# Loops over chunks and tiles written out, and another order of VectorE's work in the first unit of each chunk

**Profiler page.** One profiled execution on the slowest core, in us unless ns is written; L12 is line 12 of the kernel. 1 busy time (PEld: TensorE's weight loads), 2 busy tenths in 40 slices (PEclk: granted clock), 3 DMA queues, 4 the chain that ended last, 5 costly groups with the idle time before them and its releaser, 6 DMA issues.

```text
span 1098.3 us, 25728 instructions
## 1 busy us (share of the span) xinstructions
PE 1037.5 (94%) x10168; PEld 892.6 (81%) x10168; DVE 670.6 (61%) x1726; ACT 510.3 (46%) x1127; POOL 22.3 (2%) x54
## 2 busy tenths in 40 slices
PE   3776999999999999999999999999999999999996
PEld 3665778888878887888788888898999999998995
DVE  5897998788778778887886354333333333333332
ACT  3674665555555565565555444333332333333321
POOL 3310000000000000000000000000000000000000
PEclk9999999999999999999999999999999999999998
DMA  4521111211111111112110430102002020010100
GB/s 158 188 90 37 38 37 44 63 49 51 49 59 47 38 55 51 37 38 66 38 38 16 173 115 0 58 1 58 1 1 58 1 58 1 21 37 0 29 0 29
DMA packets 63587, 52.91 MB, mean 48 GB/s; under 512 B 27120, under 2 KB 55920, under 8 KB 63472
## 3 DMA queue, kind: packets, MB, share of 16 engines
q1 hardware_dynamic: 63472, 51.32, 15.4%
HBM read 41.88 MB, written 9.44 MB: 47 GB/s over the span
## 4 chain that ended last, share of the span: by engine, by line
PE 80%; DVE 8%; ACT 6%; issue 3%; SPq 1%; DMA 1%; DVEq 0%; ACTq 0%
PE psum L767 24%; PE psum L769 23%; PE psum L768 23%; ACT rz L950 3%; PE psum L619 3%; PE psum L611 2%; PE psum L697 1%; PE psum L702 1%; DVE rd L1274 1%; SPq L441 1%; PE psum L709 1%; DVE state L1328 1%; DVE w_lo L1409 1%; PE psum L748 1%; DVE att L1306 1%
## 5 line engine op out<-in xcount | busy, mean ns | idle before, releaser
L925 ACT CAST g_hi<-g_full 128x512 fp32r<-128x512 f32 x168 | 104.1, 620 | 228.6 <-DVE g_full L1421 151.8
L767 PE MATMUL psum<-x_hi,w_hi 128*128 128x512 f32 x432 | 177.4, 411 | 5.4 <-DVE g_full L1421 2.7
L1471 DVE SCALAR_TENSOR_TENSOR g_full<-psum,g_full 128x512 f32<-128x512 f32 x96 | 66.4, 692 | 184.7 <-ACT g_full L1159 184.7
L1409 DVE TENSOR_TENSOR g_lo<-g_full,g_hi 128x512 fp32r<-128x512 f32 x168 | 115.8, 689 | 89.2 <-ACT g_hi L925 89.2
L769 PE MATMUL psum<-x_hi,w_lo 128*128 128x512 f32 x432 | 169.6, 393 | 0.0
L768 PE MATMUL psum<-x_lo,w_hi 128*128 128x512 f32 x432 | 169.2, 392 | 0.0
L1159 ACT ACTIVATE g_full<-psum 128x512 f32<-128x512 f32 x96 | 57.3, 597 | 194.8 <-PE psum L769 194.8
L767 PE MATMUL psum<-w_hi,g_hi 128*128 128x384 f32 x384 | 129.4, 337 | 0.7 <-DVE g_lo L1409 0.7
L769 PE MATMUL psum<-w_hi,g_lo 128*128 128x384 f32 x384 | 129.5, 337 | 0.0
L768 PE MATMUL psum<-w_lo,g_hi 128*128 128x384 f32 x384 | 129.0, 336 | 0.0
L950 ACT ACTIVATE rz<-rd,head_mask 96x256 f32<-96x256 f32 x220 | 99.9, 502 | 19.7 <-DVE rd L1274 19.4
(11 more groups left out here) (139 smaller groups left out, 1824.8 us busy)
## 6 DMA issues: line engine op xcount, KB each, us to landing
w_raw<-in_moe_w_out SPq DMA_DIRECT2D x7, 768.0 KB, 6.9
vt<-in_v SPq DMA_DIRECT2D x48, 96.0 KB
vn<-in_v SPq DMA_DIRECT2D x48, 96.0 KB, 4.2
x_scratch<-x_out SPq DMA_DIRECT2D x18, 256.0 KB, 2.4
x_in<-x_scratch SPq DMA_DIRECT2D x6, 768.0 KB, 4.5
out_y<-o_sb SPq DMA_DIRECT2D x24, 192.0 KB
rt<-in_r SPq DMA_DIRECT2D x44, 96.0 KB
kt<-in_k SPq DMA_DIRECT2D x44, 96.0 KB
```

The costliest lines, as they stand in the source:

```text
L767: mm(o, a_hi, b_hi, start=first, stop=False, skip_group_check=True)
L925: return nc.scalar.copy(hi, src).then_inc(ready, 1)
L1409: return tt(lo, src, hi.bitcast(F32), SUB).then_inc(ready, 1)
L1471: nc.vector.scalar_tensor_tensor(g_full[:, f % 2, :], psum[:, h_bank(f), :], 0.0, g_full[:, f % 2, :], op0=ALU.max, op1=MUL).then_inc(q_re ...
```

**Old kernel.**

- Time, median of 3: 1102.99 us
- Profiled execution: its time, its span: 1100.0 us, 1098.3 us
- TensorE matmul busy: 1037.5 us (94%)
- VectorE busy: 670.6 us (61%)
- ScalarE busy: 510.3 us (46%)
- TensorE busy from 303 to 406 us (one turn of the chunk loop): 100.47 of 103 us
- VectorE busy in the same stretch: 81.99 us
- TensorE busy in the first 100 us: 66.92 us
- Granted TensorE clock, mean: 0.99

**Computes.**

```python
for t in range(S):                                   # r, k, v, w: 4 x 8 x 768 x 48
    cur = einsum('bhd,bhe->bhde', u[None] * kt, vt)
    y[:, :, t] = einsum('bhd,bhde->bhe', rt, state + cur)
    state = wt[:, :, :, None] * state + einsum('bhd,bhe->bhde', kt, vt)

x = y as (batch * step) x (head * channel)           # 3072 x 384
x = (sigmoid(x @ w_gate) * (x @ w_val)) @ w_out      # d_ff 1536
h = x @ w_in                                         # d_ff 2048
out = (max(h, 0) * max(h, 0)) @ w_out2
```

**Modification.** The five kinds of `Fori` loops become Python loops, so each turn is in the program with constant numbers. In the first unit of a chunk ScalarE sets level 3 aside before it splits the gated tile, and VectorE does level 3 with level 2 in slot 1, the pair products' last one and the sums in slot 3 behind level 5, and the block products in slot 7. A wait for the sums stands in slot 4.

```diff
-            with sp.Fori(2, NC - 1) as c:
+            for c in range(2, NC - 1):
                 window(c, 0)
...
-            with sp.Fori(0, NC - 1) as t:
+            for t in range(0, NC - 1):
...
-            with pe.Fori(2, NC - 1) as c:
+            for c in range(2, NC - 1):
                 chunk(c, c - 1)
...
-            with pe.Fori(1, NC // 2) as t2:
+            for t2 in range(1, NC // 2):
                 tile(t2 * 2, 0)
                 tile(t2 * 2 + 1, 1)
...
                 feed(m, 0, 1)
                 take_kg(c * G, TR)
+                set_aside(c * G, 3)
                 feed(m, 0, 2)
-                set_aside(c * G, 3)
                 set_aside(c * G, 4)
...
-            with act.Fori(2, NC - 1) as c:
+            for c in range(2, NC - 1):
...
-            with act.Fori(1, NC // 2 - 1) as t2:
+            for t2 in range(1, NC // 2 - 1):
...
                 elif slot == 1:
                     if g == 0:
                         next_level(n, 2)
-                    ahead("rk3", "sums")
+                        next_level(n, 3)
+                    else:
+                        ahead("rk3", "sums")
                 elif slot == 2:
                     if g > 0:
                         next_level(n, 2)
                     feed_lo(m, FPU * g)
-                    ahead(*F_STEPS)
-                    next_level(n, 3)
-                    ahead(*G_STEPS)
+                    if g > 0:
+                        ahead(*F_STEPS)
+                        next_level(n, 3)
+                        ahead(*G_STEPS)
                 elif slot == 3:
                     next_level(n, 4)
                     next_level(n, 5)
+                    if g == 0:
+                        ahead("rk3", "sums")
                 elif slot == 4:
+                    if not (last and g == G - 1):
+                        dve.wait_ge(blk.sem, blk_after(n + 1, "sums"))
                     decay_state(n - 1, (g - 1) % G)
...
+                elif slot == 7 and g == 0:
+                    ahead(*F_STEPS, *G_STEPS)
                 elif slot == 8:
                     feed_lo(m, FPU * g + 2)
...
-            with dve.Fori(2, NC - 1) as c:
+            for c in range(2, NC - 1):
...
-            with dve.Fori(1, NC // 2 - 1) as t2:
+            for t2 in range(1, NC // 2 - 1):
```

**Outcome.** Change in run time: +2.4%.

The changed kernel took 1128.14 us (median of four runs, 1127.23 to 1129.84) against 1102.73 us for the kernel before: a ratio of 1.0237, 95% interval 1.0224 to 1.0249, so 25 us slower. The prediction was 1131 us.

What follows compares the result with a forecast made beforehand. TensorE was taken to bound the kernel. Late loads cost 26 to 35 us over five chunks, less 2 to 4 us for boundaries, giving plus 22 to 33: 1131 us, range 1115 to 1143.

Steps and rivals of the forecast that it cites:

- the load: Load of r, k, w for the unit after next: waits for the moved block products, reaching TensorE by 26 to 35 us.
- The delay of the load: After the near weights on VectorE: load issued near 329.2, some 9.4 us later, landing 8 to 10 us after that.
- VectorE's stop: VectorE, running in order, stands still for 8 to 9 us until the late load lands.
- The way to TensorE: Through VectorE's state update, feeding that unit's pair products: 5 to 7 us reach TensorE in each of five chunks.
- VectorE's idle time: About 2 us a unit on VectorE, 8.0 us in four units, absorbing part of its standstill.
- The gain counted for the loops: At the chunk loop's boundaries: writing loops out removes TensorE's 1.1 us wait; 2 to 4 us taken off in all.
- The gain of the earlier levels: Chunk's first unit: level-6 keys come about 1.3 us sooner, but little of TensorE's 1.4 us wait counted as gained.
- The strongest way to the other side: Load issued alone lands in some 4 us, VectorE's idle time swallows the delay: 1098 us; chance of faster 0.08.

**Why the prediction was right, and which steps were off.**

**The main cause is the load, and it was named.** r, k and w of the unit after next share a buffer with those of the next unit, so their load waits until the next unit's block products are done. The change put these products of a chunk's first unit behind the near weights. In the profile after, they end at 339.74 us, the load is issued at 339.77, and VectorE stands still for 7.1 us until w arrives and its next product starts at 348.95. With a buffer of its own for that load, and the work in the changed order on every computing engine, the kernel took 1099.19 us instead of 1128.14 us. With the products in slot 7 as the only change to the kernel before it took 1133.54 us against 1102.36 us. The first shows that the late load is needed for the loss, the second that the products' place is enough for it.

**The products had some room that the prediction did not see.** It named them as what the load waits for. In the kernel before, the last of them ended at 315.91 us, but ScalarE's copy of the keys at the blocks' edge, which reads the same buffer, ran until 319.54, and the load was issued at 319.80 (VectorE's and ScalarE's timelines before):

```profile
315.66 0.25 DVE L1259 TENSOR_TENSOR kg<-kw,ww 128x96 f32<-128x96 f32 x1
```

```profile
319.27 0.27 ACT L934 COPY kg<-kt 128x96 f32<-128x96 f32 x1
```

Measured from the chunk's store of its result, at 305.96 us before and 318.15 us after, the products end 11.6 us later and the load is issued 7.8 us later.

**The delay of the load was sized well.** The prediction had the load issued when VectorE comes free of the near weights, plus 1.2 us for the seven products, 9.4 us later than before. The products took 1.27 us; the delay was 7.8 us, as the near weights are done 1.5 us earlier in the chunk than before. From issue to use went 9.2 us where 8 to 10 were expected. VectorE's stop was forecast at 8 to 9 us and was 7.1 us.

**The way to TensorE was another, and that its size came out right is luck.** The prediction took VectorE's idle time off the stop and let the rest, 5 to 7 us a chunk, reach TensorE through the state update that its pair products wait for. (Five chunks at 5 to 7 us are 25 to 35 us; it wrote 26 to 35.) Between this kernel and the one with a buffer of its own for the load, chunks 2 to 5 differ by 5.6 to 6.2 us each, which is the size that was forecast. But TensorE stopped earlier than at the state update, at the value tile, which needs VectorE's gated product of the tile before, and only for 3.0 to 3.3 us; its pair products of the second unit then waited for nothing in chunk 3 and for 0.7 to 1.0 us, for their keys, in chunks 2, 4 and 5.

The other part, which the prediction left out, is the clock. In chunk 3 the granted clock behind the stop was 0.52 from 353.5 to 360 us, the lower level of 1.2 GHz, and 14 matmuls took 6.32 us, from 353.56 to 359.88. At 0.23 us each, with 0.43 us for the first as elsewhere behind a switch, they would take 3.42 us, so 2.9 us are lost, nearly as much as by the stop of 3.3 us. Chunk 3 is the worst of them: in chunks 2, 4 and 5 the matmuls ran at the lower level for some 3 to 3.5 us only. Of the 23.2 us by which chunks 2 to 5 are longer together, TensorE is busy longer for 8.5 us, at the lower clock, and waits for the rest. The Trainium skill, "TensorE: Matmul & The Clock Gate", section "HAM oscillation — how this bites in real kernels", tells of a kernel whose TensorE waits for a transfer at each tile: the clock drops over the wait, and the work behind it starts at half rate. This trace agrees, with the 3.3 us of wait ahead of the 0.52, only that TensorE waits here for VectorE, and VectorE for the transfer. In chunks 2 and 4 it differs a little: the clock fell about 1 us after the wait had ended. The same page of the Trainium skill, section "Wait — 56ns, not 53.3ns?", gives 426.7 ns from start to start for 512 columns at the lower level; the trace shows 0.43 us.

**The gain counted for the loops was not shown.** The prediction took 2 to 4 us off for the boundaries. The wait of 1.1 us at the boundary did vanish, but the loops written out alone took 1102.01 us against 1102.36 us, ratio 0.9994 with 1 inside its interval of 0.9984 to 1.0004: in the written-out code TensorE's pair products of units 2, 3 and 4 came 24.6 to 24.7 us apart instead of 24.35 us, behind a state update that was a little late. With the load on time, loops and order together did gain 3.2 us (1099.19 us against 1102.36 us), so the sum has about the right size here too, but not from the loops alone. The order with the loops kept was not run, so how much each gives beside the other stays open.

**The gain of the earlier levels was read rightly as small.** The wait for the level-6 keys in a chunk's first unit was 1.4 us and is now a wait of 1.0 us for the state, since the pair sums run ahead of it. With the load on time, the changed order with the loops written out is 0.30% faster than the kernel before, 0.20% to 0.41%; the loops alone gave 0.06% at the middle of their interval. With the products right behind the sums, in front of the state, the wait for the state was 2.0 us, and the kernel took 1104.71 us.

**The strongest way to the other side did not come.** It needed a load that lands in about 4 us; it took 9.2 us to its first use.

**What to carry to other kernels.**

Before work is moved back because nothing near it waits for it, look for whom it sets a buffer free: the last reader of a shared buffer decides when the next load is issued. Here seven products of 0.25 us, moved back by 11.6 us, became the last reader in place of another engine's copy, and made a load without slack 7.8 us later. Where the order is wanted for other reasons, give that one load a buffer of its own, if need be in memory that lies idle at that time. A stop of TensorE has to be counted with the stretch of lower clock behind it, which here cost between half and nearly all of the stop again.

**What the runs showed of the hardware that was not expected.**

In chunk 3 a stop of 3.3 us was followed by 14 matmuls at 0.43 us instead of 0.23 us, some 2.9 us lost at a granted clock of 0.52, and the clock was full again from 360 us on. The price of such a stop is not fixed: behind stops of 3.2 and 3.1 us in chunks 2 and 4 the first matmuls still ran at 0.23 us, and the lower level lasted 3 to 3.5 us. A wait of 2.7 to 2.8 us at the value tile near 102 us, which both the changed kernel and the one with the buffer of its own have, was followed by such a stretch in the profile of the first, from 103.7 to 107.1 us, and by none in that of the second. Writing the loops out took away the 1.1 us in which TensorE waited for nothing visible at the turn of the chunk loop, but gave the kernel nothing that is clear of noise: 1102.01 us against 1102.36 us.
